# A fused float32 attention, gating and feed-forward kernel: v's last pair loaded behind q, sums of x split up, one low part of y on GpSimd, finer steps in the first batch

**Profile.** The page is one execution under the profiler, slowest core; times in us unless marked ns, Lnnn a source line. Parts: engine busy times, 40 slices in busy tenths (PEclk is TensorE's granted clock), DMA queues, the critical chain, the costliest instruction groups (busy, mean ns, idle before and its releaser), DMA issues.

```text
span 1403.2 us, 20513 instructions
## 1 busy us (share of the span) xinstructions
PE 1362.8 (97%) x7485; PEld 1192.9 (85%) x7485; DVE 939.4 (67%) x1523; ACT 658.0 (47%) x1093; POOL 743.3 (53%) x544
## 2 busy tenths in 40 slices
PE   5989999999999999999999999999999999999997
PEld 5888989999998989897888888888888888888886
DVE  7777878787888888753445567655575555755554
ACT  5754555555655555533444335433354434533332
POOL 6593847484756657432664455535464354723420
PEclk9999999999999999999999999999999999999999
DMA  7523141414141322023423211151121511121112
GB/s 187 134 57 91 39 110 24 97 35 96 40 91 55 75 70 56 34 91 129 130 72 138 61 60 31 60 179 31 60 61 31 180 60 42 49 87 68 56 46 60
DMA packets 203071, 107.88 MB, mean 77 GB/s; under 512 B 138560, under 2 KB 180672, under 8 KB 201984
## 3 DMA queue, kind: packets, MB, share of 16 engines
q1 hardware_dynamic: 198432, 105.79, 26.4%
q10 hardware_dynamic: 4576, 1.25, 0.4%
HBM read 88.12 MB, written 18.87 MB: 76 GB/s over the span
## 4 chain that ended last, share of the span: by engine, by line
PE 69%; DVE 11%; SPq 9%; issue 4%; POOL 4%; ACT 3%; DMA 1%; DVEq 0%
PE psum L1030 9%; PE psum L1032 9%; PE psum L1031 9%; PE psum L964 7%; PE psum L966 7%; PE psum L967 7%; PE psum L764 6%; SPq L497 4%; SPq L503 4%; DVE vn_full L2011 2%; DVE stats L2000 1%; DVE tmp_u L2018 1%; PE psum L753 1%; PE psum L754 1%; PE psum L752 1%
## 5 line engine op out<-in xcount | busy, mean ns | idle before, releaser
L1656 POOL TENSOR_TENSOR w_lo<-w_full,w_hi 128x768 fp32r<-128x768 f32 (+1 forms) x72 | 176.9, 2459 | 159.8 <-ACT w_hi L1219 159.0
L2180 DVE TENSOR_TENSOR r_buf<-psum,r_buf 128x512 f32<-128x512 f32 x260 | 178.8, 689 | 80.5 <-PE psum L1032 73.5
L1030 PE MATMUL psum<-hid_hi,w_hi 128*128 128x512 f32 x576 | 226.0, 392 | 2.5 <-DVE hid_lo L2145 2.3
L1032 PE MATMUL psum<-hid_hi,w_lo 128*128 128x512 f32 x576 | 225.1, 391 | 0.0
L1031 PE MATMUL psum<-hid_lo,w_hi 128*128 128x512 f32 x576 | 224.7, 390 | 0.0
L1219 ACT ACTIVATE hid_full<-psum 128x512 f32<-128x512 f32 x128 | 76.6, 598 | 231.6 <-PE psum L967 231.6
L964 PE MATMUL psum<-ub_hi,w_hi 128*128 128x512 f32 x448 | 176.1, 393 | 0.0
L967 PE MATMUL psum<-ub_hi,w_lo 128*128 128x512 f32 x448 | 174.5, 389 | 0.0
L966 PE MATMUL psum<-ub_lo,w_hi 128*128 128x512 f32 x448 | 174.4, 389 | 0.0
L1445 ACT ACTIVATE hid_hi<-hid_full 128x512 fp32r<-128x512 f32 x128 | 79.6, 630 | 144.4 <-DVE hid_full L2170 117.3
L2152 DVE SCALAR_TENSOR_TENSOR hid_lo<-hid_full,hid_hi 128x512 fp32r<-128x512 f32 x128 | 92.0, 719 | 58.2 <-ACT hid_hi L1445 58.2
(11 more groups left out here) (173 smaller groups left out, 3351.0 us busy)
## 6 DMA issues: line engine op xcount, KB each, us to landing
w_full<-in_moe_w_ch SPq DMA_DIRECT2D x40, 512.0 KB, 3.6
w_full<-in_moe_w_ch SPq DMA_DIRECT2D x40, 256.0 KB, 2.6
v_full<-in_v SPq DMA_DIRECT2D x64, 128.0 KB, 2.7
u_scratch<-us SPq DMA_DIRECT2D x32, 256.0 KB, 2.0
r_buf<-u_scratch SPq DMA_DIRECT2D x16, 512.0 KB, 8.6
out_dram<-obuf SPq DMA_DIRECT2D x8, 1024.0 KB, 6.7
k_full<-in_k SPq DMA_DIRECT2D x62, 128.0 KB, 2.6
q_full<-in_q SPq DMA_DIRECT2D x60, 128.0 KB, 2.7
```

The costliest lines, as they stand in the source:

```text
L1030: mm(o, w2_hi[:, s, r, wc], hid_hi[:, s, r, ch], start=(fresh and r == 0), stop=False)
L1032: last = mm(o, w2_lo[:, s, r, wc], hid_hi[:, s, r, ch], start=False, stop=(full and r == 1))
L1656: return nc.gpsimd.tensor_tensor(o, a, hi.bitcast(F32), ALU.subtract)
L2180: ve.tensor_tensor(r[:, n, ch, :], psum[:, n, :], r[:, n, ch, :], ALU.add).then_inc(e_ready.sem, 1)
```

**Starting point.**

| what | value |
|---|---|
| time, median of 3 | 1404.87 us |
| profiled execution: time / span of its core | 1405.08 us / 1403.2 us |
| TensorE busy (matmul) | 1362.8 us, 97% of the span |
| VectorE / GpSimd / ScalarE busy | 939.4 / 743.3 / 658.0 us |
| mean granted clock of TensorE | 0.994 of full |
| period of one batch of the loop | 74.6 us |

**Task.**

```python
# attention: softmax of q over the head's width, of k over the tokens
q_s = softmax(q, axis=-1);  k_s = softmax(k, axis=2)
x = einsum(q_s, einsum('bhsd,bhse->bhde', k_s, v))     # (8, 576, 512) after the transpose
# gating block
h = gelu_tanh(x @ w_in);  u, v = split(h)
v_n = (v - mean) / sqrt(var + 1e-6) * g_ln
x = x + (u * (einsum('ts,bsd->btd', w_sg, v_n) + b_sg)) @ w_out
# second block
u = x + (x^T @ U @ V)^T
out = u + relu(u @ w_ch1) @ w_ch2                       # w_ch1 512 x 2048
```

**Modification.**

- Loads: of the second two pairs of a batch, v of pair 3 is now asked for after both q's instead of before them.
- Sums of x (for the residual), on GpSimd: in the loop the sums 2 and 3 move from the normalization part to between the low parts of g; in batch 0 the four are spread among other operations. The low part of v's pair 3 is made later on GpSimd, and its high part later on ScalarE.
- y: ScalarE copies the second y tile to SBUF, and GpSimd instead of VectorE makes its low part. The last batch keeps this on VectorE.
- Batch 0, v half: its first two token tiles are summed by quarters of x as these arrive, between the last two x products, in place of some filler matmuls; the transposes of w_sg are first copied to SBUF, then split.
- Batch 0, weights: w_in's u half is split in two steps and w_out in four, each w_out quarter followed by the low part of g that goes with it; the small weights move to the batch's start on ScalarE, and forward on VectorE.
- Last batch: the first hidden group's two halves are read out earlier, the second product gets a bank of its own, and the group behind it is cut in two around the last mixes.

```diff
 sp, load_pairs:
                     load_k(nc.sync, b, p)
-                    load_v(nc.sync, b, p)
+                    if p != 3:
+                        load_v(nc.sync, b, p)
                 for p in pairs:
...
                     load_q(nc.sync, b, p)
+                if 3 in pairs:
+                    load_v(nc.sync, b, 3)
 pe, batch 0:
-            warm(5, 4, (xl_ready.sem, xl_ready.done(0, 0)))
-            qT(0, 3, (xl_ready.sem, xl_ready.done(0, 0)))
-            warm(1, 3, (xl_ready.sem, xl_ready.done(0, 1)))
-            x(0, 2, (xl_ready.sem, xl_ready.done(0, 1)))
             warm(3, 3, (qTl_ready.sem, qTl_ready.done(0, 2)))
+            qT(0, 3)
+            v_first(0, 0, False)
+            v_first(1, 0, False)
...
+            x(0, 2)
...
             x(0, 3)
...
-            v_half(0, 0)
+            for j in range(2):
+                v_first(j, 3, False)
+                v_first(j, 3, True, last=True)
             turn_wsg(0)
-            v_half(0, 1)
             turn_wsg(1)
-            v_half(0, 2, (vg_ready.sem, vg_ready.done(0, 0)))
+            v_half(0, 2)
...
-            pe.wait_ge(s_lo["win_u"], 1)
-            pe.wait_ge(hi_wsg, TT)
+            pe.wait_ge(s_lo["win_u"], 2)
+            pe.wait_ge(out_wsg, TT)
 pe, y_t_first_two:
                 for kk in range(3):
+                    if is_first(b):
+                        pe.wait_ge(s_lo["wout"], kk + 1)
 pe, batch:
-                if first:
-                    pe.wait_ge(s_lo["wout"], KT)
...
-                    x(n, 1, (yl_ready.sem, yl_ready.done(b, 1)))
-                    x(n, 2, (yl_ready.sem, yl_ready.done(b, 2)))
+                    pe.wait_ge(yl_ready.sem, yl_ready.done(b, 0))
+                    x(n, 1, (yf_ready.sem, yf_ready.done(b)))
+                    x(n, 2, (yl_ready.sem, yl_ready.done(b, 1)))
...
-                mix(b, 1)
+                mix(b, 1, (hl_ready.sem, hid_n(0, 1)) if last else None)
...
-                    plain1(1, 1)
+                    plain1(1, 1, (0, 1))
                 mix(b, 2, (wc_ready.sem, wc_ready.done(b, 0)))
                 mix(b, 3, (wc_ready.sem, wc_ready.done(b, 1)))
+                if last:
+                    plain1(1, 1, (2, 3))
 act, batch:
                 if first:
-                    wout_h()
+                    wout_h(0)
                 g_h(b, 0)
+                if first:
+                    for j in range(1, KT):
+                        wout_h(j)
...
                 if not last:
-                    v_hi_(n, 3)
-                    v_4(n, 3)
                     k_exp(n, 2)
                     q_exp(n, 2)
                     k_exp(n, 3)
+                    v_hi_(n, 3)
                     q_exp(n, 3)
                     kv_h(n, 2)
+                    v_4(n, 3)
...
                 if not last:
+                    y_f(b)
                     kv_h(n, 3)
...
+                if last:
+                    plain_hid_h(0, 0)
+                    plain_hid_h(0, 1)
 pool, batch:
                     q_mul(n, 1)
+                g_l(b, 0)
                 if first:
-                    wout_l()
-                g_l(b, 0)
+                    wout_l(0)
+                    wout_l(1)
                 g_l(b, 1)
                 if first:
+                    wout_l(2)
+                else:
+                    x_sum(b, 2)
+                    x_sum(b, 3)
+                g_l(b, 2)
+                if first:
+                    wout_l(3)
+                    g_l(b, 3)
+                    v_lo_(n, 2)
                     x_sum(b, 0)
+                    q_sub(n, 2)
                     x_sum(b, 1)
+                    k_lo_(n, 2)
                     x_sum(b, 2)
+                    q_sub(n, 3)
+                    q_mul(n, 2)
+                    x_sum(b, 3)
                     v_lo_(n, 3)
...
+                else:
+                    v_lo_(n, 2)
+                    g_l(b, 3)
+                    q_sub(n, 2)
                     k_lo_(n, 2)
                     q_sub(n, 3)
                     q_mul(n, 2)
+                    v_lo_(n, 3)
+                if not last:
                     q_mul(n, 3)
                     k_lo_(n, 3)
+                    y_l(b)
 dve, batch:
                 y_l(b, 0)
-                if not last:
+                if last:
+                    y_l(b, 1)
+                else:
                     kv_inv(n, 3)
-                y_l(b, 1)
+                y_l(b, 2)
...
-                t1_l(b)
-                if last:
+                else:
                     plain_hid_l(0, 0)
                     plain_hid_l(0, 1)
+                t1_l(b)
```

More of the change, by code:

```diff
@@ L58 @@
 T1_BANK = 5
+FIRST_BANK = 2
 W_SLOT = (0, 1, 0, 1)
@@ L70 @@
 T_AT = {OP_T1: 0, OP_T4: 1, OP_T2: 2, OP_T3: 3}
-QT_SLOT_0 = (0, 1, 1, 2)
-X_SLOT_0 = (2, 0, 0, 1)
+QT_SLOT_0 = (0, 1, 1, 1)
+X_SLOT_0 = (2, 0, 0, 3)
+V_BANK_0 = (4, 5, 0, 1, 7)
 WSG_SLOT = (1, 3, 1, 3, 1)
@@ L138, in qt_slot, with v_bank @@
     return (QT_SLOT_0 if is_first(b) else QT_SLOT)[p]
+def v_bank(b, j):
+    return (V_BANK_0 if is_first(b) else V_BANK)[j]
 def x_slot(b, m):
@@ L147, in plain_bank @@
     if g == 0:
-        return Y_BANK2 if row else V_BANK2
+        return FIRST_BANK if row else V_BANK2
     return W_BANK if row else X_BANK
@@ L343, in halves @@
             return t.rearrange("p (a n) -> p a n", a=2)
-        ld_w = {n: sem("ld_" + n) for n in ("win_v", "win_u", "wout", "wsg", "u", "v", "b", "g")}
+        ld_w = {n: sem("ld_" + n) for n in ("win_v", "win_u", "wout", "wsg", "u", "v", "bg")}
         ld_k, ld_v, ld_q = ([sem(f"ld_{x}{s}") for s in range(2)] for x in "kvq")
@@ L364, in fused_block @@
         s_const = sem("s_const")
-        s_zero = sem("s_zero")
         s_ones = sem("s_ones")
@@ L370, in fused_block @@
         pe_wsg = sem("pe_wsg")
+        out_wsg = sem("out_wsg")
         hi_wsg = sem("hi_wsg")
@@ L433, in fused_block @@
         yh_ready = event("yh_ready", 5)
-        yl_ready = event("yl_ready", 5)
+        yl_ready = event("yl_ready", 4)
+        yf_ready = event("yf_ready", 1)
+        ylp_ready = event("ylp_ready", 1)
         t1_done = event("t1_done", 1)
@@ L746, in v_half @@
                     pe.wait_ge(*free)
-                o = psum[:, V_BANK[j], :]
+                o = psum[:, v_bank(b, j), :]
                 cols = slice(j * P, (j + 1) * P)
@@ L827, in y_t_first_two @@
                     kmax_T(n, 1)
+                if is_first(b):
+                    pe.wait_ge(s_lo["wout"], KT)
                 pe.wait_ge(gl_ready.sem, gl_ready.done(b, 3))
@@ L849, in y, with t1 @@
                 last.then_inc(y_done.sem, 1)
-            def t1(b):
+            def t1(b, final):
                 o = psum[:, T1_BANK, :]
@@ L856, in t1 @@
                     if i in (0, 4):
-                        pe.wait_ge(yl_ready.sem, yl_ready.done(b, max(i, 3)))
+                        pe.wait_ge(yl_ready.sem, yl_ready.done(b, max(i, 3) if final else max(i, 3) - 1))
+                    if i == 1 and not final:
+                        pe.wait_ge(ylp_ready.sem, ylp_ready.done(b))
                     mm(o, u4[:, j], y_hi[:, j], start=(i == 0), stop=False)
@@ L879, in turn_wsg @@
                 if js >= 2:
-                    pe.wait_ge(hi_wsg, js - 1)
+                    pe.wait_ge(out_wsg, js - 1)
                 s = WSG_SLOT[js]
@@ L897, in _ @@
             pe.wait_ge(s_const, 4)
-            pe.wait_ge(s_ones, 4)
+            pe.wait_ge(s_ones, 6)
             kmax_T(0, 0)
@@ L916, in _, with v_first @@
             kv(0, 3)
-            warm(5, 4, (xl_ready.sem, xl_ready.done(0, 0)))
-            qT(0, 3, (xl_ready.sem, xl_ready.done(0, 0)))
-            warm(1, 3, (xl_ready.sem, xl_ready.done(0, 1)))
-            x(0, 2, (xl_ready.sem, xl_ready.done(0, 1)))
             warm(3, 3, (qTl_ready.sem, qTl_ready.done(0, 2)))
-            x(0, 3)
-            pe.wait_ge(s_lo["win_v"], 2)
-            v_half(0, 0)
+            qT(0, 3)
+            def v_first(j, kk, lo, last=False):
+                o, cols = psum[:, v_bank(0, j), :], slice(j * P, (j + 1) * P)
+                if lo:
+                    r = mm(o, xT_hi[:, kk, cols], win_lo[:, kk, G:2 * G], start=False, stop=last)
+                else:
+                    mm(o, xT_hi[:, kk, cols], win_hi[:, kk, G:2 * G], start=(kk == 0), stop=False)
+                    r = mm(o, xT_lo[:, kk, cols], win_hi[:, kk, G:2 * G], start=False, stop=False)
+                if last:
+                    r.then_inc(v_done.sem, 1)
+            pe.wait_ge(s_hi["win_v"], 1)
+            pe.wait_ge(xl_ready.sem, xl_ready.done(0, 0))
+            v_first(0, 0, False)
+            v_first(1, 0, False)
+            pe.wait_ge(xl_ready.sem, xl_ready.done(0, 1))
+            v_first(0, 1, False)
+            v_first(1, 1, False)
+            x(0, 2)
+            pe.wait_ge(s_lo["win_v"], 1)
+            v_first(0, 0, True)
+            v_first(0, 1, True)
+            warm(2, 2, (qTl_ready.sem, qTl_ready.done(0, 3)))
+            x(0, 3)
```

(186 more changed lines are left out.)

4 lines of the change are left out of this document (2 added, 2 removed).

**Forecast.** TensorE was taken to bound the changed part, so the change is worth the gaps it closes: 5.5 (loop) + 4.5 (batch 0) + 3 (batch 7) + 1 (clock) = 14 us, giving 1391 us, range 1385 to 1399.

**Outcome.** The edit saved 1.4% of the run time.

The changed kernel takes 1384.41 us (median of 4 runs, 1383.83 to 1384.93) against 1404.45 us (median of 4, 1402.76 to 1406.17), a ratio of 0.9857 with a 95% interval of 0.984 to 0.9874.

The account below looks back on a forecast made before the run.

Parts of the forecast that it names:

- The loop's gain: Loop: q lands earlier, the chain to k's low part of pair 2 moves up; 0.9 us in six batches, 5.5 us.
- The low part of y that went from VectorE to GpSimd: Loop: GpSimd takes y's low part and makes v's pair 3 between q products; named within the 1408 us case.
- The strongest way to slower: Loop: GpSimd late for q's last transposes, about 2 us in six batches, 12 against 8.5 us won; 1408 us; slower 0.04.
- Batch 0: 4.5 us: Batch 0: most g low-part waits go, v half ends sooner, wait before kv of pair 2 shrinks little; 4.5 us.
- the 2.8 us wait before kv of pair 2: Batch 0: this wait ends as k's low part is done and shrinks little, as GpSimd stays full.
- no clock given back: Batch 0: clock of 0.57 over 6 us after the long wait cost 2.6 us; none counted, as that wait stays.
- The v half ended 1.5 us sooner rather than 2: Batch 0: v sums in place of filler matmuls end the v half about 2 us sooner.
- TensorE's listed waits for g's low parts: Batch 0: with w_out quarters interleaved, most of the 3.2 us of waits for g's low parts goes.
- GpSimd stays full: Batch 0: GpSimd stays full, so the 2.8 us wait before kv of pair 2 shrinks little.
- Batch 7: 3 us: End of batch 7: the 2.3 us hidden-tile wait and an earlier one for y's low part, about 0.9 us, go; 3 us.
- 1 us of the clock behind it: Behind batch 7's gap: clock of 0.66 for 5 us cost 1.7 us; 1 us counted with the gap closed.
- The wait of 2.3 us for the hidden tile: End of batch 7: this wait of TensorE goes, part of the 3 us.

**Why the prediction was right in direction and too small.**

The change made the kernel 20.0 us faster (1404.45 to 1384.41 us), and the forecast was 14 us (1391 us, range 1385 to 1399). **The main cause of the measured outcome is the loop: its batch period fell from 74.5 to 72.1 us, six times over 14.4 us of the 20.9 us between the two profiled spans.** Three parts of the change make it, each measured by taking it back alone in the changed kernel: the sums of x at their old place on GpSimd lengthen the batch by 1.06 us, v's pair 3 loaded ahead of q by 0.98 us, y's low part on VectorE by 0.47 us; all three taken back give 74.6 us and 1397.9 us.

- **The loop's gain was put at one gap a batch, TensorE's wait for k's low part before it multiplies k and v of pair 2 ("kv of pair 2"): 0.9 us in each of six batches, given as 5.5 us in all.** This is the step that failed: the loop gave 14.4 us. The gap that it names was right in cause and size: q landed earlier and TensorE's 5.07 us in front of kv of pair 2 became 4.21 us. But it is one of three, and the forecast put moving the sums of x and y's low part at nothing, which bring 1.5 us a batch. The cost of the sums was not on GpSimd but on VectorE, and no wait in the trace is put down to them; what the trace of the kernel before did show is one VectorE instruction of one shape that took from 0.55 to 1.67 us. Sum 2 started 0.05 us ahead of VectorE's normalization of one tile of v, and that instruction took 1.67 us instead of 0.54 us. With the sums back in their old place the kernel took 1389.1 us; with sums 2 and 3 also held there until that instruction had ended, it took 1383.1 us and the period was 72.1 us. So it is the overlap and not the order of GpSimd's list. The Trainium skill, page "SBUF — State Buffer", section "Who interferes with whom", says that a VectorE instruction in a 2-port mode and a GpSimd instruction want the same pair of ports, that the one which issues first holds it for the whole instruction and that the other blocks fully. This case agrees as far as it shows it: beside a sum of x that had started 0.05 us earlier the instruction took 1.67 us and ended 0.29 us behind the sum, against 0.54 us alone. The mode in which it ran is in no trace.
- **The low part of y that went from VectorE to GpSimd was named only as a risk on GpSimd.** It was a gain. The listed waits of x for y's low parts before were 1.8 us in all, and making this low part on VectorE again cost 0.47 us a batch, 3.0 us in time.
- **The strongest way to slower, GpSimd late for q's last transposes by 2 us in each loop batch.** In the loop it did not happen: the transposes follow the y part without a gap. In batch 0 it did, once, by 2.53 us.
- **Batch 0: 4.5 us, with the 2.8 us wait before kv of pair 2 almost as it was and no clock given back.** It gave 2.4 us, and both conditions failed. That wait shrank from 2.79 to 0.34 us, and the clock was at half for 3.4 us instead of 6.8 us, worth about 1.5 us, since TensorE stood idle in 0.4 of the 6.8 us. The v half ended 1.5 us sooner rather than 2, and TensorE's listed waits for g's low parts fell from 2.5 to 0.6 us there. But two waits that the forecast did not have took most of this back: 1.93 us before the column maxima and 2.53 us before q's last transposes. That GpSimd stays full was right; its work now holds TensorE up at these two places. Leaving out 2.0 us of V's low part on VectorE shortened the first wait by 0.7 us, as much as GpSimd's low part of v beside it became shorter (2.04 to 1.32 us), and the second not at all. In the other runs that keep batch 0 as changed, batch 1 started between 133.7 and 134.7 us, against 135.5 us in this profile and 137.9 us in that of before. So part of the shortfall in batch 0 is chance: in the profiled execution of the changed kernel the half clock fell behind the second wait, where it costs its full 1.7 us.
- **Batch 7: 3 us, and 1 us of the clock behind it.** Measured 2.5 us and 1.6 us. The wait of 2.3 us for the hidden tile did not go but shrank to 0.9 us, now for ScalarE. The half clock of 3.4 us behind it is gone altogether, which the forecast had counted at 1 of 1.7 us: the granted clock is 1.00 over the 5 us from 627 us on, against 0.66 at the same place of the program before, over the 5 us from 646 us on.

The two waits of TensorE in batch 0 after the change:

```profile
96.31 0.71 PE L689 MATMUL psum<-ident,colmax 128*128 128x128 f32 x4 [1.93 <-DVE colmax L2006]
...
109.00 0.66 PE L725 MATMUL psum<-ident,q_full 128*128 128x128 f32 x4 [2.53 <-POOL q_full L1745]
```

What stays open: whether the two waits go when GpSimd's list in batch 0 is shortened or ordered otherwise, which the traces suggest and no run tried, and what decides in which runs, and at which place of batch 0, the clock falls.

**What to carry to other kernels.**

In a loop that keeps TensorE nearly full, lay the starts of the same matmuls of one period side by side against their own steady spacing; the list of waits here held some 1.3 of the 2.4 us a batch that could be won. The work of one engine can cost time on another that it overlaps, though no wait names it: look for one VectorE instruction whose duration differs between places (0.54 and 1.67 us for the same shape) and see what GpSimd runs there, then move that work or hold it for a moment. Count every short wait of a loop body once per iteration before setting a size to a change.

**What the runs showed of the hardware.**

- The SBUF-to-SBUF normalization of 128x512 elements in float32 on VectorE ended 0.2 to 0.3 us behind the end of the GpSimd instruction that it overlapped, in the cases looked at (two of them recorded as one row taken as halves): 1.67 us against a sum just started, 0.93 us against a low part 0.64 us into its 1.29 us, 0.56 us against a sum about to end, and 0.54 us alone.
- It goes the other way too. A low part of v on GpSimd (128x640) took 2.04 us beside V's low part on VectorE and 1.32 us with that left out. In the kernel before, a sum of x on GpSimd took 2.12 us where it ran in part beside V's low part, and 1.4 us elsewhere in batch 0.
- In this loop the three small costs added up almost exactly: 1.06 + 0.98 + 0.47 us a batch one by one, 2.49 us together.
- The same program part does not always meet the same clock. With the same gaps of TensorE in batch 0 (1.9 and 2.5 us), the granted clock fell to 1.2 GHz for 3.4 us behind the second gap in the changed kernel and did not in the one with v's pair 3 loaded ahead of q again, so single profiles of such a kernel differ by 1.7 us for that reason alone. Where the half clock came between the two gaps, with the sums of x put back, it cost nothing: q's last transposes started at 108.9 us there, at 109.0 us in the changed kernel, and the second gap was 1.57 us instead of 2.53 us.
